# Attention and two mixers on one core: softmax sums turned by TensorE and stored as five rows of 128, with the load queue reordered

**Profile.** One profiled execution on the slowest core, in us unless ns is written; L12 is line 12 of the kernel. 1 busy time (PEld: TensorE's weight loads), 2 busy tenths in 40 slices (PEclk: granted clock), 3 DMA queues, 4 the chain that ended last, 5 costly groups with the idle time before them and its releaser, 6 DMA issues.

```text
span 1095.7 us, 21136 instructions
## 1 busy us (share of the span) xinstructions
PE 997.6 (91%) x6976; PEld 942.4 (86%) x6976; DVE 634.7 (58%) x1232; ACT 533.6 (49%) x1280; POOL 298.3 (27%) x291
## 2 busy tenths in 40 slices
PE   4977977787798797999999999999999999999997
PEld 4876866676687686999999999888999999999997
DVE  5977876786788797886778766456312212212220
ACT  4976866676787687454444434353211211221220
POOL 6656555555476654300000000135000000000000
PEclk9988988988989999999999999999999999999999
DMA  4223322222322221300000000031000000000000
GB/s 97 59 57 71 71 60 49 58 55 61 69 54 50 44 37 24 97 14 0 0 0 0 0 0 0 1 115 58 1 22 1 22 22 0 22 22 0 22 22 22
DMA packets 93629, 37.70 MB, mean 34 GB/s; under 512 B 84000, under 2 KB 84896, under 8 KB 93600
## 3 DMA queue, kind: packets, MB, share of 16 engines
q1 hardware_dynamic: 93312, 37.00, 14.8%
q10 hardware_dynamic: 288, 0.33, 0.1%
HBM read 32.51 MB, written 4.80 MB: 34 GB/s over the span
## 4 chain that ended last, share of the span: by engine, by line
PE 57%; DMA 22%; SPq 8%; issue 7%; DVE 3%; ACT 2%; POOL 1%; POOLq 0%; DVEq 0%; ACTq 0%
DMA sum_rows<-rsums 19%; PE psum L635 18%; PE psum L637 18%; PE psum L636 18%; SPq L363 3%; SPq L362 3%; SPq L384 1%; DMA raw_qk<-in_k_dram 1%; DMA raw_v<-in_v_dram 1%; PE psum L723 1%; PE psum L799 1%; PE psum L588 1%; DVE k_lo L1173 1%; ACT stage_out L998 0%; SPq L368 0%
## 5 line engine op out<-in xcount | busy, mean ns | idle before, releaser
L588 PE MATMUL psum<-kT_hi,qT 128*128 128x288 f32 x320 | 113.9, 369 | 53.6 <-ACT probs L837 48.9
L1003 ACT ACTIVATE h_hi<-psum 128x288 fp32r<-128x288 f32 x96 | 39.4, 410 | 245.9 <-PE psum L637 245.9
L606 PE MATMUL psum<-ident,probs 128*128 128x128 f32 x800 | 131.5, 292 | 8.1 <-DVE pT_lo L1071 3.8
L1054 DVE TENSOR_REDUCE neg_max<-psum 128x1 f32<-128x576 f32 (+1 forms) x160 | 120.5, 753 | 6.5 <-PE psum L588 4.0
L606 PEld LDWEIGHTS psum<-ident,probs 128*128 128x128 f32 x800 | 99.0, 149 | 28.2 <-DVE pT_lo L1071 17.6
L588 PEld LDWEIGHTS psum<-kT_hi,qT 128*128 128x128 f32 x320 | 67.2, 210 | 63.9 <-ACT probs L837 49.4
L837 ACT ACTIVATE probs<-psum,neg_max 128x576 f32<-128x576 f32 (+1 forms) x160 | 118.4, 740 | 5.8 <-DVE neg_max L1054 3.3
L1245 DVE SCALAR_TENSOR_TENSOR h_lo<-psum,h_hi 128x288 fp32r<-128x288 f32 x96 | 43.9, 458 | 125.8 <-ACT h_hi L1003 125.8
L635 PE MATMUL psum<-u_hi,wc_hi 128*128 128x288 f32 x384 | 114.2, 297 | 0.2 <-DVEq L1239 0.2
L635 PE MATMUL psum<-h_hi,wc_hi 128*128 128x288 f32 x384 | 113.7, 296 | 0.0
L636 PE MATMUL psum<-u_lo,wc_hi 128*128 128x288 f32 x384 | 113.3, 295 | 0.0
(11 more groups left out here) (127 smaller groups left out, 2786.0 us busy)
## 6 DMA issues: line engine op xcount, KB each, us to landing
stage_w<-in_moe_w_ch_dram SPq DMA_DIRECT2D x8, 768.0 KB, 4.4
rb<-sum_rows SPq DMA_DIRECT2D x32, 144.0 KB, 4.4
out_dram<-stage_out SPq DMA_DIRECT2D x8, 576.0 KB, 3.7
raw_qk<-in_q_dram SPq DMA_DIRECT2D x32, 128.0 KB
raw_qk<-in_k_dram SPq DMA_DIRECT2D x32, 128.0 KB
raw_v<-in_v_dram SPq DMA_DIRECT2D x32, 128.0 KB
w_raw<-in_moe_w_k_dram SPq DMA_DIRECT2D x4, 512.0 KB, 5.9
w_raw<-in_moe_w_v_dram SPq DMA_DIRECT2D x4, 512.0 KB, 5.6
```

The lines of the kernel that those rows point to most:

```text
L588: ins = t.matmul(bank[:, x, 0:HALF], qT[i][:, tile * P:(tile + 1) * P], keys[:, x * HALF:(x + 1) * HALF], start=(n == 0), stop=(n == 1))
L606: ins = t.transpose(bank[:, at:at + P], probs[i][:, tile, at_key:at_key + P], ident[:, :])
L1003: a.activation(h2_hi[:, f, :], psum[:, f % 4, 0:HALF], ACT.Relu).then_inc(h2_hi_ready, 1)
L1054: d_.tensor_reduce(neg_max[0:m, at:at + 1], score_banks[at][0:m, :, 0:HALF], AX.XY, ALU.max, negate=True).then_inc(maxed, 1)
```

**Starting point.**

- median of three runs: 1093.23 us (1092.89 to 1094.23)
- profiled execution: 1097.79 us, of which the span of the engines 1095.7 us
- PE busy: 997.6 us, 91% of the span
- PE weight loads busy: 942.4 us, 86%
- VectorE busy: 634.7 us, 58%
- ScalarE busy: 533.6 us, 49%
- GpSimd busy: 298.3 us, 27%
- DMA: 93629 packets, 84000 of them under 512 B

**Reference program.**

```python
q_rot, k_rot = rotate(q), rotate(k)                 # rope, per head
scores = scale * q_rot @ k_rot^T                    # 576 x 576 per head, 32 heads
attn = exp(scores - max) ; attn = attn / (sum(attn) + 1e-9)
x = attn @ v                                        # -> [4, 576, 512]

xk, xr = mu_k*x + (1-mu_k)*x_prev, mu_r*x + (1-mu_r)*x_prev
v = relu(xk @ w_k)**2 @ w_v ; x = sigmoid(xr @ w_r) * v     # "gated"

h = relu(x^T @ w_tok1) @ w_tok2 ; u = x + h^T               # "token"
out = u + relu(u @ w_ch1) @ w_ch2                           # "channel"
```

**Change tried.** The sums now lie in `sums`, [128, 2, 128], a head's five values at columns 64 to 68. Behind the last product of the first span (unit V2) PE transposes this 128 x 128 block into columns 320 to 447 of `o_bank`; `copy_o_lo` of that span copies 448 columns in place of 256, so that rows 64 to 68 bring the five rows of sums into `o_lo`. `invert` works on 5 partitions x 128 columns in place of 128 x 5, waits for that copy, and stands at the end of VectorE's slot. `sums_out` writes five rows of 512 B. In SyncE's queue `next_v`, the weights and `next_qk` are arranged around the new place of the sums. The unit orders of the three engines change. `k2_hi` moves down by 1536 B and now shares bytes with the end of the second half of `stage_w`, so the load of the channel weights waits for the last gated product (`v_ready`).

```diff
-    ORDER = steps("T0 T1 S0 P0 S1 T2 V0 T3 V1 V2 T4 S2 T5 P1 S3 V3 T6 T7 S4 V4 V5 V6 V7")
-    ACT_ORDER = steps("H0 H1 P0 P1 P2 H2 E0 H3 v0 O0 E1 H4 H5 E2 H6 H7 P3 E3 O1 E4")
-    DVE_ORDER = steps("I0 M0 L1 P0 P1 L2 M1 L3 P2 O0 M2 L4 L5 M3 L6 L7 M4 P3 O1")
+    ORDER = steps("T0 T1 S0 P0 T2 S1 V0 T3 T4 V1 S2 V2 T5 S3 T6 P1 V3 T7 V4 S4 V5 V6 V7")
+    ACT_ORDER = steps("H0 H1 P0 H2 P1 P2 E0 H3 H4 E1 O0 H5 v0 E2 H6 H7 P3 E3 O1 E4")
+    DVE_ORDER = steps("M0 L1 L2 M1 P0 P1 L3 L4 P2 M2 O0 L5 M3 L6 L7 M4 P3 O1 I0")
-    LAST_DVE_ORDER = steps("I0 L0 L1 X0 L2 X1 L3 O0 X2 L4 X3 L5 X4 L6 X5 L7 X6 O1 X7")
+    LAST_DVE_ORDER = steps("L0 L1 X0 L2 X1 L3 O0 I0 X2 L4 X3 L5 X4 L6 X5 L7 X6 O1 X7")
...
-        o_lo = r("o_lo", [P, SPAN[1][2]])
+        SUMS = SPAN[1][2]
+        o_lo = r("o_lo", [P, SUMS + P])
...
-        sums = r("sums", [P, 2, NT])
-        rsums = r("rsums", [P, 2, NT])
+        sums = r("sums", [P, 2, P])
+        inverted = r("inverted", [P, P])
...
-        r = Region(STAGE_END, RB)
+        r = Region(STAGE_END - (STAGE - KT * S) * FLOAT, RB)
...
             def sums_out(it, kk):
                 sp.wait_ge(sum_inv, upto(it, kk, 1, 1))
-                sp.dma_start(sum_rows[bass.ds(it * 2 + kk, 1), :].rearrange("o (t p) -> p (o t)", p=P),
-                             rsums[:, kk % 2, :], allow_slow_non_contiguous=True).then_inc(sums_stored, 16)
+                at = kk % 2 * D
+                sp.dma_start(sum_rows[bass.ds(it * 2 + kk, 1), :].rearrange("o (t p) -> t (o p)", p=P),
+                             inverted[at:at + NT, :]).then_inc(sums_stored, 16)
...
                 if not start:
-                    sums_out(it, -1)
+                    sums_back(it, -2)
                     next_v(it, 0)
-                    sums_back(it, -1)
                 if w is not None:
                     load_w1(w, it, first, tiles)
                 if more:
                     next_qk(it, 0)
-                sums_out(it, 0)
+                if not start:
+                    sums_out(it, -1)
+                    sums_back(it, -1)
                 next_v(it, 1)
-                sums_back(it, 0, first=start)
                 if more:
                     next_qk(it, 1)
+                sums_out(it, 0)
...
+            sp.wait_ge(v_ready, KD * CHUNKS)
             with sp.Fori(0, B) as b:
                 for j, w in enumerate((w_ch1, w_ch2)):
...
-                if n == WHOLE[-1]:
+                if n == 0:
                     ins.then_inc(v_used, 1)
+                if keys[-1] == FULL and s == 0:
+                    pe.wait_ge(expd, upto(it, kk, NT, NT))
+                    ins = t.transpose(o_bank[:, SUMS:SUMS + P], sums[:, i, :], ident[:, :])
                 if keys[-1] == FULL:
                     ins.then_inc(summed, 1)
...
-                             accum_out=sums[0:m, i, tile:tile + 1]).then_inc(expd, 1)
+                             accum_out=sums[0:m, i, D + tile:D + tile + 1]).then_inc(expd, 1)
...
-                width = SPAN[s][2]
+                width = SUMS + P if s == 0 else SPAN[s][2]
                 a.activation(o_lo[i * D:i * D + D, 0:width], o_bank[D:P, 0:width], ACT.Copy).then_inc(o_lo_ready, 1)
...
-                dve.wait_ge(expd, upto(it, kk, NT, NT))
+                me = slice(i * D, i * D + NT)
+                dve.wait_ge(o_lo_ready, upto(it, kk, 2, 1))
                 if not first:
                     dve.wait_ge(sums_stored, it * 32 + (16 * kk - 16))
-                d_.tensor_scalar(rsums[:, i, :], sums[:, i, :], 1e-9, None, ALU.add).then_inc(sum_plus, 1)
+                d_.tensor_scalar(inverted[me, :], o_lo[me, SUMS:SUMS + P], 1e-9, None, ALU.add).then_inc(sum_plus, 1)
                 dve.wait_ge(sum_plus, upto(it, kk, 1, 1))
-                d_.reciprocal(rsums[:, i, :], rsums[:, i, :]).then_inc(sum_inv, 1)
+                d_.reciprocal(inverted[me, :], inverted[me, :]).then_inc(sum_inv, 1)
...
+            d_.memset(o_bank[:, SPAN[0][2]:SUMS], 0.0)
```

More of the change, by code:

```diff
@@ L163, in attention_rwkv_mixer @@
         sin = r("sin", [P, NT, D])
-        RB = (END - S * FLOAT - 160) // 32 * 32
+        RB = (END - S * FLOAT - 32 - 3 * P * FLOAT) // 32 * 32
         assert r.at - base <= RB
@@ L382, in sums_back @@
                 if i == 0 and not first:
-                    sp.wait_ge(x_scaled, it)
+                    sp.wait_ge(x_scaled, it + (kk // 2 + 1))
                 sp.dma_start(rb[i * D:i * D + D, :], sum_rows[bass.ds(it * 2 + kk, 1), 0:S].to_broadcast([D, S])).then_inc(rb_in, 16)
@@ L432, in _ @@
             last = HEADS // 2 - 1
+            sums_back(last, -2)
+            next_v(last, 0)
             sums_out(last, -1)
-            next_v(last, 0)
             sums_back(last, -1)
[L436 to L439, removed]
+            for kk in range(2):
+                sums_out(last, kk)
+                sums_back(last, kk)
             sp.wait_ge(span_out, 2 * HEADS)
@@ L510, in _ @@
             pool.sem_inc(k_roped, 1)
+            pool.sem_inc(x_scaled, 1)
             pool.wait_ge(tables_in, 32)
@@ L888, in slot @@
                             act.wait_ge(omu_ready, 1)
-                            act.wait_ge(x_scaled, KD)
+                            act.wait_ge(x_scaled, KD + 1)
                         mix2(0, 0, n, after=False)
@@ L933, in gated @@
                 if more:
-                    act.wait_ge(x_scaled, HEADS // 2)
+                    act.wait_ge(x_scaled, HEADS // 2 + 1)
                     for m in range(2 * KD):
@@ L1114, in slot @@
                             wait_for_room(dve)
-                            dve.wait_ge(x_scaled, KD)
+                            dve.wait_ge(x_scaled, KD + 1)
                         mix(0, 0, n)
@@ L1180, in gated @@
                 if more:
-                    dve.wait_ge(x_scaled, HEADS // 2)
+                    dve.wait_ge(x_scaled, HEADS // 2 + 1)
                     for m in range(2 * KD):
```

**Estimate beforehand.** Late loads behind SyncE's wait for the sums' store stretch attention slots from 10.6 to 13.15 us. -79.1 (loads) + 31 x 0.6 (inversion) + 31 x 0.1 (copy, transpose) + 0.5 = -56.9 us: median 1036, range 1016 to 1058.

**After the run.** Change in run time: -5.6%.

| | before | after |
|---|---|---|
| median | 1093.73 us (1092.89 to 1098.25) | 1032.82 us (1032.55 to 1033.29) |
| profiled execution | 1097.79, span 1095.7 | 1033.29, span 1031.4 |
| granted clock of PE, mean | 0.967 | 0.996 |
| DMA packets, under 512 B | 93629, 84000 | 72957, 63168 |

The ratio is 0.944, with an interval of 0.941 to 0.946: 60.9 us between the medians, 64.5 between the two profiled executions. The forecast was a median of 1036 and -56.9 us for the profiled execution.

What follows compares the result with a forecast made beforehand.

Steps and rivals of the forecast that it cites:

- 1. The store and the queue: SyncE's queue: a row store of 3 us ends late loads, slot from 13.15 to 10.6 us, worth 79 us.
- 2. The inversion: VectorE at the slot's end: reciprocal of 5 x 128 takes 0.96 us, +0.6 us a slot, bounds 0 and +0.8.
- 3. Copy and transpose: ScalarE's wider copy (0.16 us) and PE's extra transpose (0.14): mostly hidden, 0.1 us a slot, bounds 0 and 0.3.
- 4. The orders: New unit orders of the engines: little to win, taken as 0, bounds -0.2 and +0.3 us.
- 5. The way back: Sums' return through `rb` to V0: 10.0 us of 11.6 available, fits by 1.6; late `rb` costs 0 to 15.
- 6. The last slot: The last slot's inversion stands between mixing steps: +0.5 us, bounds 0 and 1.3.
- 7. The channel weights: First two loads go out behind the last gated product: price 0, with cover of 8.2 and 9.6 us.
- A: Attention: the inversion hides or the new orders win its cost; slot of 10.6 us, 1015 us; chance 0.14.
- B: Attention: the sums' return or waits between full engines make slots of 11.6 to 12.2 us, 1046 to 1064; chance 0.15.
- C: SyncE's queue: the row store stays slow (9.3 us), its wait ahead of value loads: +67 us, 1160 us; chance 0.04.
- D: Value loads: their own loading causes the stalls; slot stays 13.15 us, 1093 give or take 5; chance 0.05.

Runs made afterwards that it cites:

- e6: The kernel after with the old unit orders of PE, ScalarE and VectorE, the inversion still at VectorE's end: 1038.31 us (0.947).
- e11: e2 with SyncE's queue in the order of the kernel before, the store of rows kept: 1014.61 us.
- e7: The kernel before, 640-element store kept, with only `sums_back` moved behind the loads of its half: 1059.99 us against 1097.48 (0.966).
- e2: The kernel after, but VectorE inverts 128 x 5 before PE's transpose, at the slot's head; SyncE stores from `o_lo`: 1014.15 us (0.937).
- e4: The kernel after plus a second store of 640 elements behind each store of rows, with nobody waiting for it: 1107.33 us, one execution.
- e10: e2 with GpSimd's last weight pieces ahead of its wait for the last values: 1012.39 us (0.936).
- e12: The kernel after with GpSimd's last weight pieces ahead of its wait for the last values: 1031.48 us (0.953).
- e3: The kernel after plus a second store of 640 elements that `sums_back` also waits for: 1148.77 us against 1082.46 for before, one execution.
- e9: e2 unchanged, run again on another chip: 1014.20 us (0.938).

**Why the prediction was right.**

The forecast of the profiled execution missed by 7.6 us (-64.5 against -56.9), and it holds two errors that partly cancel: the 31 slots came out 8.8 us below the sum (-66.2 against -57.4) and the last slot 3.3 us above it. The rest, -1.9 us, is at the start and behind the last gated product, which the sum had at 0.

**1. The store and the queue: right in size, and more certain than I thought.** The store takes 1.2 us, below my lower bound of 2.3, which was the 2 KB load of `mu`; since SyncE isn't the bound, as the sum had it, that changed nothing. The undisturbed slot taken from the earlier trace rows, 10.6 us, is the base that carried the forecast (the trace has eight such periods, not seven, with the same mean): e6, with the old orders, runs at 11.21, and less the 0.59 of the inversion this is 10.62. What I had not seen is that the two edits of this part overlap: the short store alone lifts the whole stall (e11), the order alone 37.5 us of it (e7), under half.

**2. The inversion: right.** 0.943 us against 0.96; 6.1 ns a column from (943 - 190) / 123, against 6.2 from the earlier trace rows. The estimate by the Trainium skill's page "VectorE: DVE Perf Modes", section "First, the fixed hardware budget", 8.3 ns, is above both. On the path it costs 0.59 us a slot (e2 against after), forecast 0.6. The addition is longer than taken (404 ns median against 210).

**3. Copy and transpose: right in kind.** 540 ns against 380 for the copy, +0.16 as worked out. The transpose lasts 0.27 us in its row (239.06 in after), but it overlaps its neighbour and starts 0.12 behind it, which is what my 0.14 stood for. Less the inversion, e6 has both and a slot of 10.62, so little of the 0.1 us a slot shows.

**4. The orders: the term that was mis-sized.** Taken as 0 with a bound of -0.2; e6 shows -0.23 to -0.29 us a slot, 7 to 9 us. The slots came out 8.8 us below the sum, 0.28 us each: this term is most of it, and part 3, which I took at 0.1, the rest. I had argued from VectorE's 95%: it became 97% (10.88 of 11.19). The last slot took back over a third of this, and that the two errors have opposite signs is luck; but the forecast doesn't hang on the term: e6, with the old orders, is at 1038.3 us.

**5. The way back: fits, with more room.** From `rb`'s issue at 225.98 GpSimd's split ends at 231.75, 4.2 us ahead of V0, where I had left 1.6. GpSimd waits for `rb` (34.5 us in 14 times), but V0 never for GpSimd. e4, where `rb` comes some 9 us later, uses that margin up, and PE then waits for `v_pair`.

**6. The last slot: wrong.** +0.5 with an upper bound of 1.3; it was +3.8. The step that failed is that I looked only at where the inversion stands, and there too it was mis-sized: it holds the mixing up by 1.1 us. The larger part, 2.1 us, is GpSimd's weight pieces, which a shorter attention lets slide into the mixing and which slow VectorE's subtractions; e10 and e12 show these gone. The last 0.6 us stand in a stretch whose clock is 0.85, where it was 1.00 before.

**7. The channel weights: right.** The loads go out behind the last gated product, and ScalarE isn't idle for them:

```profile
636.11 0.36 SPq L462 DMA_DIRECT2D stage_w<-in_moe_w_ch_dram  x1
...
643.45 2.84 ACT L970 ACTIVATE wc_hi<-stage_w 128x1536 f32 x2
```

That the stretch behind it became 1.5 us shorter comes with a clock of 1.00 in its first 14 us, where it was 0.88 before; what raised it no run shows.

**The rivals.** A (10.6 us a slot) fell in after, since the inversion doesn't hide; its other half, that the new orders win what the inversion costs, is true of 0.23 to 0.29 of the 0.59 us. e2 gets to A's time by taking the inversion of 128 columns off VectorE. B fell, the three full engines ran at their rate. C's mechanism is real, and e3 shows a price near C's, part of which is the delay of `rb` that e4 shows and C didn't have; its condition, a store of over 7.2 us, was off by a factor of six. D fell: no wait of ScalarE for the values is left.

**What to carry to other kernels.**

Where a queue waits for a transfer, look first at the pieces that it is cut into, then at what stands behind the wait: here the first was enough, and the second alone brought half. When data are turned to make a transfer short, do the arithmetic on the side where it has few columns. And when a stage gets shorter, list the work of a side engine that used to end inside it: here it slid into the next step and slowed two instructions of VectorE by 2.1 us.

**What the runs showed of the hardware.**

- **Stores by element.** 640 elements of 4 B took 8.6 to 11.5 us, the same 2.5 KB as five rows 1.2 us (issue to the next step that waits).
- **They slow what is behind them.** `rb` took 3.1 us to land in after (median over all) and was used 12.0 us after its issue behind such a store, in the cycle of e4 that is shown, though nobody waited for the store.
- **The kernel that is full of them differs from chip to chip.** Before has medians of 1081.0, 1082.5 and 1097.5 us on three chips, and 1093.7 beside the first runs of after; after has 1032.8 there and 1032.3 on the chip of the 1097.5, and the kernel of e2 and e9 1014.2 on each of the other two. That it is the stores whose time differs isn't shown: before was traced on one chip only.
- **The reciprocal's time follows the columns.** 190 ns at 128 x 5, 943 at 5 x 128, 1954 at 128 x 288: 6.1 to 6.3 ns a column between any two of them, with 5 partitions or 128.
- **VectorE beside GpSimd.** A subtraction of two SBUF operands, 128 x 288, took 1.52 us beside a `w_lo` of GpSimd and 0.45 alone; GpSimd's own took 1.36 and 1.58 there, and 1.28 in before [the row at 433.71].
